# Row transpositions moved behind later products in a Strassen-like MLP stage

### Which function is being tuned?

```python
def _moe_ref(x, w_in, w_out, g_ln) -> np.ndarray:
    h = x @ w_in
    h_max = np.max(h, axis=-1, keepdims=True)
    e = np.exp(h - h_max)
    sm = e / (np.sum(e, axis=-1, keepdims=True) + 1e-09)
    solu = h * sm
    mu = np.mean(solu, axis=-1, keepdims=True)
    var = np.mean((solu - mu) ** 2, axis=-1, keepdims=True)
    ln = (solu - mu) / np.sqrt(var + 1e-06) * g_ln
    return (ln @ w_out).astype(np.float32)

def reference(**kwargs):
    ...
    attn_out = _attn_ref(**attn_kwargs)
    B, H, S, D = attn_out.shape
    x = np.ascontiguousarray(attn_out.transpose(0, 2, 1, 3)).reshape(B * S, H * D)
    x = _moe_ref(x=x, **moe_kwargs)
    return _moe2_ref(x=x, **moe2_kwargs)
```

### Which lines change?

On TensorE the second row of a pair step is transposed behind the third product and no longer behind the second, and the third row behind the sixth product and no longer behind the fourth. The sums and copies on ScalarE and VectorE change places with the high and low halves of those rows accordingly. On GpSimd the normalization of row tile 5 goes ahead of the low halves of the four weight sums. No operation is added or removed.

```diff
--- before.py
+++ after.py
@@ -668,9 +668,9 @@
             for tile in range(PLAIN - 1):
                 norm(0, tile)
             x_sums_of(PAIRED[0])
+            norm(0, PLAIN - 1)
             for n in range(4):
                 w1_sum_low(n)
-            norm(0, PLAIN - 1)
             for p in PAIRED:
                 joins(p)
                 if p + 1 in PAIRED:
@@ -999,12 +999,12 @@
                 if tiles:
                     transposed_high(*at(tiles[0]))
                 copy_out(p, 0)
+                copy_out(p, 1)
                 if tiles:
                     transposed_high(*at(tiles[1]))
-                copy_out(p, 1)
+                copy_out(p, 2)
                 if tiles:
                     transposed_high(*at(tiles[2]))
-                copy_out(p, 2)
                 group, step = 2 * (p // 3) - 1, p % 3
                 if step == 2:
                     group += 1
@@ -1278,12 +1278,12 @@
                 if tiles:
                     transposed_low(*at(tiles[0]))
                 total_of(p, 0)
+                total_of(p, 1)
                 if tiles:
                     transposed_low(*at(tiles[1]))
-                total_of(p, 1)
+                total_of(p, 2)
                 if tiles:
                     transposed_low(*at(tiles[2]))
-                total_of(p, 2)
                 total_of(p, 3)
                 dve.wait_ge(summed, first(p, SUMS, 3))
                 row_top(a, c)
@@ -1569,16 +1569,14 @@
                 product(0, A11, B11)
                 pe.wait_ge(xp_lo, first(p, OPERANDS, 2))
                 product(1, A12, B21)
-                if tiles:
-                    next_row(tiles[1])
                 pe.wait_ge(xp_lo, first(p, OPERANDS, 4))
                 pe.wait_ge(wsum_lo, 1)
                 product(2, S1, T1)
+                if tiles:
+                    next_row(tiles[1])
                 pe.wait_ge(xp_lo, first(p, OPERANDS, 5))
                 pe.wait_ge(wsum_lo, 2)
                 product(3, S2, T2)
-                if tiles:
-                    next_row(tiles[2])
 
                 pe.wait_ge(copied, first(p, COPIES, 1))
                 pe.wait_ge(xp_lo, first(p, OPERANDS, 7))
@@ -1588,6 +1586,8 @@
                 pe.wait_ge(summed, first(p, SUMS, 1))
                 pe.wait_ge(xp_lo, first(p, OPERANDS, 6))
                 product(1, S4, B22)
+                if tiles:
+                    next_row(tiles[2])
 
                 pe.wait_ge(copied, first(p, COPIES, 2))
                 pe.wait_ge(wsum_lo, 3)
```

### Where does the old version spend its time?

The page is one execution under the profiler, slowest core; times in us unless marked ns, Lnnn a source line. Parts: engine busy times, 40 slices in busy tenths (PEclk is TensorE's granted clock), DMA queues, the critical chain, the costliest instruction groups (busy, mean ns, idle before and its releaser), DMA issues.

```text
span 866.7 us, 17160 instructions
## 1 busy us (share of the span) xinstructions
PE 851.3 (98%) x6321; PEld 714.8 (82%) x6321; DVE 661.7 (76%) x1273; ACT 586.9 (68%) x1092; POOL 401.6 (46%) x544
## 2 busy tenths in 40 slices
PE   7999999999999999999999999999999999999998
PEld 5666666676677988889799999999999999999996
DVE  7999999999937865646664878768768768768975
ACT  4888998888866655535573776666666667666664
POOL 4676888667626767535430333323332323323331
PEclk9999999999999999999999999999999999999999
DMA  6913441343001120000034201000000000000001
GB/s 163 231 44 86 94 107 34 84 111 126 3 1 51 52 70 0 2 2 1 1 98 142 78 1 37 0 1 37 1 1 5 34 1 1 36 0 1 36 0 37
DMA packets 30814, 39.16 MB, mean 45 GB/s; under 512 B 4752, under 2 KB 18448, under 8 KB 30736
## 3 DMA queue, kind: packets, MB, share of 16 engines
q1 hardware_dynamic: 30352, 37.99, 15.9%
q10 hardware_dynamic: 384, 0.16, 0.1%
HBM read 33.43 MB, written 4.72 MB: 44 GB/s over the span
## 4 chain that ended last, share of the span: by engine, by line
PE 87%; DVE 7%; issue 3%; ACT 2%; POOL 1%; DVEq 0%; ACTq 0%; POOLq 0%
PE m_ps L1503 23%; PE f_ps L1644 23%; PE y_ps L1526 10%; PE s_ps L1419 8%; PE o_ps L1460 7%; PE h_ps L1553 6%; PE h_ps L1387 4%; DVE ntop L1106 3%; PE t_ps L1435 2%; DVE kept L1116 2%; PE s_ps L1414 1%; PE lt_ps L1540 1%; ACT expd L745 1%; DVE solu L1200 1%; POOL w_lo L547 1%
## 5 line engine op out<-in xcount | busy, mean ns | idle before, releaser
L685 POOL TENSOR_TENSOR w_lo<-w_rest,w_hi 128x512 fp32r<-128x512 f32 x82 | 106.9, 1303 | 247.5 <-ACT w_hi L868 247.5
L1503 PE MATMUL m_ps<-y_hi,w 128*128 128x384 f32 x768 | 212.0, 337 | 0.0
L1503 PEld LDWEIGHTS m_ps<-y_hi,w 128*128 128x128 f32 x768 | 140.5, 188 | 3.9
L745 ACT ACTIVATE expd<-s_ps,ntop 128x576 f32<-128x576 f32 x144 | 105.6, 741 | 40.5 <-DVE ntop L1106 38.9
L1503 PE MATMUL m_ps<-y_lo,w 128*128 128x384 f32 x384 | 129.2, 336 | 0.0
L868 ACT CAST w_hi<-w_rest 128x512 fp32r<-128x512 f32 x82 | 51.0, 622 | 107.2 <-PE f_ps L1644 103.8
L1116 DVE SCALAR_TENSOR_TENSOR kept<-s_ps,thresh,expd 128x576 f32<-128x576 f32 x144 | 112.7, 815 | 3.5 <-POOL thresh L563 0.6
L1106 DVE TENSOR_REDUCE ntop<-s_ps 128x1 f32<-128x576 f32 x144 | 106.9, 757 | 8.7 <-PE s_ps L1419 2.9
L1314 DVE SCALAR_TENSOR_TENSOR g<-u,z 128x384 f32<-128x384 f32 x96 | 53.6, 558 | 77.7 <-ACT u L884 77.7
L1644 PE MATMUL f_ps<-w_hi,g_lo 128*128 128x512 f32 x282 | 111.6, 396 | 0.0
L1644 PE MATMUL f_ps<-w_hi,g_hi 128*128 128x512 f32 x282 | 111.0, 393 | 0.0
(11 more groups left out here) (152 smaller groups left out, 1743.3 us busy)
## 6 DMA issues: line engine op xcount, KB each, us to landing
q_sb<-q_t SPq DMA_DIRECT2D x28, 288.0 KB, 5.0
v_sb<-v_main SPq DMA_DIRECT2D x16, 256.0 KB, 3.1
stage<-w_in SPq DMA_DIRECT2D x8, 512.0 KB, 5.4
stage<-w_in SPq DMA_DIRECT2D x16, 256.0 KB, 3.4
out<-o_sb SPq DMA_DIRECT2D x5, 768.0 KB, 3.5
w_rest<-w_out SPq DMA_DIRECT2D x7, 512.0 KB, 5.6
k_sb<-k_t SPq DMA_DIRECT2D x21, 144.0 KB, 4.5
stage<-w_out SPq DMA_DIRECT2D x4, 512.0 KB, 6.5
```

Of the source, the lines that this page charges most:

```text
L685: nc.gpsimd.tensor_tensor(w4[1][n % 2], w4_rows(n % F2, 1)[:, 0, :], f32(w4[0][n % 2]), ALU.subtract).then_inc(w4lo_made, 1)
L745: nc.scalar.activation(expd[:, tile % 2, :].rearrange("p (a b) -> p a b", a=2), s_ps[tile % 2][:, :, 0:HALF], ACT.Exp, bias=ntop[:, tile % ...
L1503: last = nc.tensor.matmul(m_ps[n % 4][:, 0:GC], w[n % F2][:, k, :], y[odd][:, k, :], start=(k == 0 and m == 0), stop=(k == C - 1 and m == 2))
```

### How fast was the old version?

| what | before |
|---|---|
| time, median of 3 runs | 869.83 us (868.48 to 870.03) |
| the profiled execution: time, span | 868.48 us, 866.7 us |
| PE busy | 851.3 us (98%) |
| DVE busy | 661.7 us (76%) |
| ACT busy | 586.9 us (68%) |
| POOL busy | 401.6 us (46%) |
| granted TensorE clock | 1.0 |

### What happened to the run time?

Slower: a run takes 0.79% more time than it did.

| | before | after |
|---|---|---|
| time, median | 869.39 us (868.48 to 870.03, 4 runs) | 876.21 us (874.79 to 877.52, 4 runs) |
| span of the profiled execution | 866.7 us | 875.8 us |
| PE busy | 851.3 us | 855.9 us |
| TensorE's waits, 270 to 470 us | 2.5 us | 7.1 us |
| mean granted TensorE clock | 1.0 | 0.997 |

The ratio is 1.0079, 95% interval 1.0055 to 1.0102: 6.8 us slower, where 1.3 us had been forecast. (In the profiled execution, the slowest of the four, 1.4 us of the longer span had come up before the first MLP began, and so not by the change: the MLP's first product starts at 245.2 us, against 243.8 us before, and its first projection at 289.40 us, against 287.97 us. Times of the two traces are 1.4 us apart for this reason.)

The account below looks back on a forecast made before the run. The prediction took TensorE, almost without a gap in the first MLP's paired stage, to set the end. Its terms, -2.5 + 3.8 = +1.3 us, gave 871.1 us, within 869.2 to 872.8.

Parts of the forecast that it names:

- it costs and brings nothing: GpSimd, before the weight-sum halves: the moved normalization fills 3.24 us of idle time, halves start under 1 us later; no effect.
- the two old waits: TensorE, second row's transposition in pairs 5 and 8: both waits of about 1.3 us go, minus 2.5 us.
- the third row comes too late: TensorE, before what follows pairs 3, 5, 6 and 8: about 0.95 us standing still, four times, plus 3.8 us.
- The only rival worked out: VectorE and ScalarE finish the third row's halves before the seventh product ends: 867.3 us; faster by over 0.2% given 0.06.

### Why the forecast missed the size

**The main cause.** The change was 6.8 us slower, and most of that is the one line moved on GpSimd. The normalization of row tile 5 was put ahead of the low halves of the weight sums. Its last step writes one of two row buffers, and tile 3 was still in that buffer, to be transposed by TensorE only behind the first projection. GpSimd stood still for 6.72 us; the four low halves behind it began at 308.11 us instead of 297.28 us (1.4 us of that is a later start of the whole stage in this trace), and TensorE waited 3.9 us for them in the first pair. With that line alone moved, the kernel before went from 869.38 to 873.56 us, 4.2 us; with that line alone put back, the changed kernel fell from 876.21 to 870.68 us, 5.5 us.

**The step that failed: "it costs and brings nothing".** The forecast laid the normalization into an idle stretch of GpSimd of 3.24 us and let the low halves start under 1 us later. That can hold only if none of the normalization's instructions waits, and it did not look at what the last of them waits for. In the old order this wait was invisible: when GpSimd came to that step, at 309.85 us, the row was long transposed. The source had it (the wait on `lt_made` for the tile two before), and the old trace had the time at which it is met: tile 3 was transposed at 304.66 us, so moved up, the step could not run before some 305.3 us, and the first low half would begin after 306.5 us instead of 297.28 us. That it was the wait and not the work was shown by keeping the new order and transposing tile 3 ahead of the projection: 871.04 us, the same as with the order put back (870.68 us) within the spread of the runs. The delay of under 1 us was wrong too: in that kernel, with the buffer free, the first low half still began some 3.3 us later than before, as the normalization's input came only near the end of the idle stretch and its steps then took 4.9 us. This delay cost nothing.

**What came on top: the clock.** Behind a wait of 3.02 us on TensorE, 4.0 us after one of 0.90 us, the granted clock went from 1.00 to 0.50 (2.4 to 1.2 GHz), and nine matmuls started some 0.42 us apart and not 0.23 us: 1.7 us more. In the kernel with the GpSimd line alone moved, the stretch behind the wait of 2.37 us had a granted clock of 0.50. The Trainium skill, page "TensorE: Matmul & The Clock Gate", Part 1 ("The HAM clock gate"), says that the array is granted 1.2 GHz after it has been idle and 2.4 GHz once it has been busy; the trace agrees with both levels, and here the lower one came behind two waits with matmuls between them. Waits of 3.9 us and 1.7 us of slow matmuls make 5.6 us, beside the 5.5 us by which putting the line back shortened the changed kernel. The trace is of the slowest of four executions; the clock's share in the others was not traced.

**Right: the two old waits go.** The second row of a pair step used to be transposed 1.3 us too early, twice. One product later its predecessor's low half was ready, and both waits are gone from the trace: minus 2.5 us by the waits listed.

**Right, and in size too: the third row comes too late.** Moved to just before the last product, its low half was not ready for the projection. The forecast had TensorE stand still for 0.95 us four times, 3.8 us. The trace lists waits of 0.8 us, 3.1 us in all, but it counts them from the end of the matmul before; from start to start a stop cost 0.95 us (matmuls 1.18 us apart, 0.23 us being usual). With only the transpositions moved the kernel took 870.68 us, 1.3 us (0.6 to 2.2) over the kernel before, and the forecast's sum was 1.3 us. The traces agree: from the first projection to the second MLP's first product behind the last transposed row it took 162.4 us, against 161.0 us before, 1.5 us more. With the third row one product earlier, and VectorE's order to match, none of these waits is left and the kernel took 867.20 us, 2.2 us under the kernel before.

**The range.** The only rival worked out was about the third row, none was about GpSimd, so it ended at 872.8 us. The two parts, each alone, add up to 4.2 + 1.3 = 5.5 us; the 6.8 us of both together has an interval of 4.8 to 8.9 us. So the times do not say whether the parts make each other worse. The traces, one of each kernel, do: from the first projection to the same product of the second MLP the full change took 168.6 us, 7.6 us over the kernel before, the GpSimd line alone 5.1 us and the transpositions alone 1.5 us, 6.6 us together. With the GpSimd line alone the third row's transposition (0.64 us) stood ahead of TensorE's longest wait and filled a part of it, 2.37 us being left; in the full change it stands behind, and the wait was 3.02 us.

### What carries over to other kernels?

Before an operation is moved up in an engine's program order, list every wait in it, those for a free buffer too, and find in the old trace when each is met; a wait that costs nothing where it stands now holds up all that is placed behind it. The Trainium skill, page "Perfetto Trace Analysis", section "Optimization Strategy", advises to go from a gap to the semaphore behind it and to what updates it; here that had to be done twice, from TensorE's gap of 3.02 us to GpSimd, and from GpSimd's gap of 6.72 us back to TensorE. When work is delayed to remove a wait ahead of it, count what is left to cover its own followers: 3.0 us from the start of the transposition to the end of the low half wanted two products of 1.45 us behind it, not one.

### What did the runs show of the hardware?

Short waits on TensorE can cost more than their length. Behind one of 3.02 us, in a stretch in which it had been busy 2.55 of 5.6 us, the granted clock fell to 0.63 on average over 4.6 us; behind one of 2.37 us (busy 2.00 of 4.3 us) it was 0.50 for the next 2.7 us. Single waits of 0.8 us or 1.3 us between busy stretches left it at 1.00. The changed kernel's four times are 874.79 and 875.01 us with a mean granted clock of 0.999, and 877.42 and 877.52 us with 0.997. A clock lower by 0.002 is some 1.8 us of the 2.6 us between them (an estimate from these figures). Only the execution of 877.52 us was traced, and 1.4 us of it arose before the MLP, so what parts the two pairs is not shown.

A wait that the profile lists is shorter than what it costs where matmuls overlap. Matmuls of 128x512 last 0.39 to 0.40 us each and start 0.23 us apart; behind a listed wait of 0.78 us the next one started 1.18 us after the one before it, 0.95 us later than usual. The matmul after that followed at 0.28 us (318.05 to 318.33 us), where the matmuls of a projection start 0.17 us apart.
